# Gated linear attention with two FFNs: far keys and far queries from the PSUM transposes on VectorE instead of from SBUF copies on GpSimd

**Trace summary.** The page is one execution under the profiler, slowest core; times in us unless marked ns, Lnnn a source line. Parts: engine busy times, 40 slices in busy tenths (PEclk is TensorE's granted clock), DMA queues, the critical chain, the costliest instruction groups (busy, mean ns, idle before and its releaser), DMA issues.

```text
span 1090.1 us, 24080 instructions
## 1 busy us (share of the span) xinstructions
PE 960.9 (88%) x9864; PEld 940.0 (86%) x9864; DVE 636.9 (58%) x1159; ACT 423.6 (39%) x801; POOL 305.1 (28%) x360
## 2 busy tenths in 40 slices
PE   0035788889989999899899999999999999999998
PEld 0034688889989889898899999999999999999998
DVE  5628589687786886976864457634344343434343
ACT  1101435434435445444354555333333333333332
POOL 4235533353443533534431234310101010101000
PEclk9999899999999989999899999999999999999999
DMA  8572852724627329235333314100000000000000
GB/s 188 143 136 52 189 108 65 147 51 112 107 52 158 60 40 193 52 109 101 60 91 62 85 34 127 30 1 23 1 22 22 1 23 1 23 1 23 1 23 22
DMA packets 164910, 74.62 MB, mean 68 GB/s; under 512 B 132864, under 2 KB 150976, under 8 KB 164800
## 3 DMA queue, kind: packets, MB, share of 16 engines
q1 hardware_dynamic: 154576, 57.15, 23.5%
q10 hardware_dynamic: 10224, 15.93, 6.6%
HBM read 51.12 MB, written 20.74 MB: 66 GB/s over the span
## 4 chain that ended last, share of the span: by engine, by line
PE 51%; issue 1%; POOL 1%; ACT 1%; DVE 1%; ACTq 0%; POOLq 0%; DVEq 0%
PE acc_ps L481 8%; PE acc_ps L482 8%; PE acc_ps L483 8%; PE h_ps L483 8%; PE h_ps L482 8%; PE h_ps L481 8%; PE at_ps L441 1%; ACTq L222 0%; PE at_ps L430 0%; PE at_ps L411 0%; PE at_ps L399 0%; PE at_ps L383 0%; ACT g L623 0%; DVE g L771 0%; PE at_ps L406 0%
## 5 line engine op out<-in xcount | busy, mean ns | idle before, releaser
L771 DVE SCALAR_TENSOR_TENSOR g<-g,h_ps 128x384 f32<-128x384 f32 x256 | 141.3, 552 | 258.9 <-ACT g L628 163.8
L543 ACT ACTIVATE g_hi<-g 128x384 fp32r<-128x384 f32 x256 | 134.0, 524 | 175.5 <-DVE g L771 175.5
L481 PE MATMUL acc_ps<-g_hi,wb_hi 128*128 128x384 f32 x384 | 139.4, 363 | 5.9 <-DVE x_mid L801 3.6
L628 ACT ACTIVATE g<-h_ps,half_bias 128x384 f32<-128x384 f32 x128 | 74.5, 582 | 175.8 <-PE h_ps L483 175.8
L778 DVE TENSOR_TENSOR g_lo<-g,g_hi 128x384 fp32r<-128x384 f32 x128 | 114.6, 895 | 42.5 <-ACT g_hi L543 42.5
L482 PE MATMUL acc_ps<-g_lo,wb_hi 128*128 128x384 f32 x384 | 132.6, 345 | 0.8 <-issue 0.8
L481 PE MATMUL h_ps<-x_hi,wa_hi 128*128 128x384 f32 x384 | 131.0, 341 | 2.5 <-DVE g L771 2.5
L623 ACT ACTIVATE g<-h_ps,half_bias 128x384 f32<-128x384 f32 x128 | 74.2, 580 | 149.5 <-PE h_ps L483 125.8
L483 PE MATMUL acc_ps<-g_hi,wb_lo 128*128 128x384 f32 x384 | 132.3, 345 | 0.0
L482 PE MATMUL h_ps<-x_lo,wa_hi 128*128 128x384 f32 x384 | 130.0, 338 | 0.0
L483 PE MATMUL h_ps<-x_hi,wa_lo 128*128 128x384 f32 x384 | 129.8, 338 | 0.0
(11 more groups left out here) (105 smaller groups left out, 1774.9 us busy)
## 6 DMA issues: line engine op xcount, KB each, us to landing
pT<-d_p SPq DMA_DIRECT2D x32, 168.0 KB, 2.8
x_mid<-in_q ACTq DMA_DIRECT2D x32, 144.0 KB, 4.8
d_q<-x_mid SPq DMA_DIRECT2D x16, 288.0 KB, 2.7
d_k<-x_mid SPq DMA_DIRECT2D x16, 288.0 KB, 3.8
d_e<-prod SPq DMA_DIRECT2D x16, 288.0 KB, 3.0
tm<-d_q SPq DMA_DIRECT2D x64, 72.0 KB, 2.5
tm<-d_k SPq DMA_DIRECT2D x64, 72.0 KB, 2.7
kS<-d_e SPq DMA_DIRECT2D x64, 72.0 KB, 2.5
```

The source lines that it names most:

```text
L481: nc.tensor.matmul(out_ap, hi_l, hi_r, start=start, stop=False, skip_group_check=True)
L543: return nc.scalar.activation(dst, src, ACT.Copy, **kw)
L628: nc.scalar.activation(g[:, s % 2, :], h_ps[:, s % 2, 0:U], ACT.Relu, bias=half_bias[:, 1:2], scale=1.0).then_inc(s_sq, 1)
L771: nc.vector.scalar_tensor_tensor(g[:, s % 2, :], g[:, s % 2, :], ops[0], h_ps[:, s % 2, 0:U], ops[1], ops[2]).then_inc(s_g, 1)
```

**Timings so far.**

| | before |
|---|---|
| time, median of 3 runs | 1093.5 us (1087.01 to 1096.17) |
| profiled execution, its own time | 1091.9 us |
| its span | 1090.1 us |
| PE busy | 960.9 us (88%) |
| DVE (VectorE) busy | 636.9 us (58%) |
| ACT (ScalarE) busy | 423.6 us (39%) |
| POOL (GpSimd) busy | 305.1 us (28%) |
| mean granted TensorE clock | 0.982 |

**Reference program.**

```python
state = zeros((B, H, D, D))
for t in range(S):
    state = alpha[:, :, t, :, None] * state + einsum('bhd,bhe->bhde', k[:, :, t], v[:, :, t])
    y[:, :, t] = einsum('bhd,bhde->bhe', q[:, :, t], state)
x = y.transpose(0, 2, 1, 3).reshape(B * S, H * D)
h = x @ w_in                                    # first FFN
x = where(h >= 1, h, where(h <= -1, 0, (h + 1) ** 2 / 4)) @ w_out
h = x @ w2_in                                   # second FFN
out = (h * clip(h + 3, 0, 6) / 6) @ w2_out
```

**Patch.** The two products of `levels` move from GpSimd to VectorE, and take their operands from the transposes in PSUM instead of ScalarE's copies in SBUF. On VectorE they stand in slots 0, 3, 6 and 9 right behind the join of the FFN's gate and ahead of the rows of the unit being prepared. `kd` waits for the transposes of the keys, `q24` for ScalarE's copy of the queries. ScalarE's copy of the keys now waits for `kd`, and TensorE's additions wait for `q24`. The join of the gate itself is as before, with its result in SBUF.

```diff
@@ TensorE
     def additions(n):
                 pe.wait_ge(s_qT, n + 1)
+                pe.wait_ge(s_q24, n + 1)
...
     def products(n, k):
                 pe.wait_ge(s_kT, n + 1)
                 pe.wait_ge(s_kd, n + 1)
-                pe.wait_ge(s_q24, n + 1)
@@ ScalarE, dims
                 copy(qT[0:R, :], q_ps[0:R, 0:U]).then_inc(s_qT, 1)
-                act.wait_ge(s_T, 2 * n + 2)
+                act.wait_ge(s_kd, n + 1)
                 copy(kT[0:R, :], k_ps[0:R, 0:U]).then_inc(s_kT, 1)
@@ VectorE
+            def levels(n):
+                a, p = n // PAIRS, ORDER[n % PAIRS]
+                dve.wait_ge(s_tab, a + 1)
+                dve.wait_ge(s_T, 2 * n + 2)
+                if n:
+                    dve.wait_ge(s_score, n)
+                halves = k_ps[0:R, 0:U].rearrange("p (c s r) -> p c s r", c=CHUNKS, s=4)
+                by = G2[0:R, p].rearrange("p c (q o) -> p c q o", o=1).to_broadcast([R, CHUNKS, 2, ROWS])
+                nc.vector.tensor_tensor(kd[0:R, 0:CHUNKS * 24].rearrange("p (c s r) -> p c s r", c=CHUNKS, s=2),
+                                        halves[:, :, 0:2, :], by, ALU.mult).then_inc(s_kd, 1)
+                dve.wait_ge(s_qT, n + 1)
+                halves = q_ps[0:R, 0:U].rearrange("p (c s r) -> p c s r", c=CHUNKS, s=4)
+                by = Q2[0:R, p].rearrange("p c (q o) -> p c q o", o=1).to_broadcast([R, CHUNKS, 2, ROWS])
+                nc.vector.tensor_tensor(q24[0:R].rearrange("p c (s r) -> p c s r", s=2), halves[:, :, 2:4, :], by,
+                                        ALU.mult).then_inc(s_q24, 1)
...
             def attention(u, s):
+                if unit_ok(a) and s < 12 and s % 3 == 0:
+                    levels(n)
@@ GpSimd
-            def levels(n):
...
-                pool.wait_ge(s_kT, n + 1)
...
-                halves = kT[0:R, :].rearrange("p (c s r) -> p c s r", c=CHUNKS, s=4)
...
-                halves = qT[0:R, :].rearrange("p (c s r) -> p c s r", c=CHUNKS, s=4)
...
             def slot(u, s):
-                if unit_ok(a) and s < 12 and s % 3 == 0:
-                    levels(n)
```

More of the change, by code:

```diff
@@ L910, in tables @@
                 nc.gpsimd.tensor_tensor(Ct[:, :, :], Ft[:, :, :, 3], DT[:, :, :, 3], ALU.mult).then_inc(s_tab, 1)
-            def levels(n):
-                a, p = n // PAIRS, ORDER[n % PAIRS]
-                pool.wait_ge(s_tab, a + 1)
-                pool.wait_ge(s_kT, n + 1)
-                if n:
-                    pool.wait_ge(s_score, n)
-                halves = kT[0:R, :].rearrange("p (c s r) -> p c s r", c=CHUNKS, s=4)
[L919 to L922, removed]
-                halves = qT[0:R, :].rearrange("p (c s r) -> p c s r", c=CHUNKS, s=4)
-                by = Q2[0:R, p].rearrange("p c (q o) -> p c q o", o=1).to_broadcast([R, CHUNKS, 2, ROWS])
-                nc.gpsimd.tensor_tensor(q24[0:R].rearrange("p c (s r) -> p c s r", s=2), halves[:, :, 2:4, :], by,
-                                        ALU.mult).then_inc(s_q24, 1)
             def from_chunk(n):
```

**Estimate beforehand.** The prediction took TensorE to bound the kernel from about 130 to 610 us. From 1093.5 us it took 10 for idle time and 9 for the clock, about 1075; it predicted 1076 us, range 1061 to 1089.

**Effect.** Change in run time: -0.66%.

| | before | after |
|---|---|---|
| median of 20 runs each | 1095.84 us | 1088.22 us |
| ratio, 95% interval | | 0.9934 (0.991 to 0.9958) |
| span of the profiled execution | 1090.1 us | 1081.6 us |
| mean granted clock of that execution | 0.982 | 0.987 |
| DVE busy, same execution | 636.9 us | 647.9 us |

The change makes the kernel 0.7% faster, 7.6 us by the medians. The forecast was 1.6%, from 1093.5 to 1076 us: the sign was right, the size less than half.

A forecast was written before the change was run, and what follows sets the result against it.

The forecast's parts named there:

- The shape of the new wait: Third pair of each unit: with additions waiting for the far queries, TensorE's wait shrinks only from 2.43 to about 1.9 us.
- The first step that failed: TensorE's waits for far keys and far queries: six units at 1.5 us give 9 us, the prologue perhaps 1 more.
- The second step that failed: Behind each unit's long TensorE wait the low clock loses 3.1 us, about 18 over six units; half counted, 9 us.
- The relief of GpSimd: On VectorE, contention with 42 us of GpSimd work goes away, set against 20 us of work gained.
- VectorE's added work: VectorE gains 28 x 0.7 = 20 us of work from the two products; two slots of lag should cover it.
- The additions' new wait: Additions wait for the second product, whose bank they overwrite, starting at 387.8 instead of 385.93; scores start some 0.6 us earlier.
- ScalarE's copy of the keys come 0.5 us later: On ScalarE the copy of the keys comes about 0.5 us later; two slots between join and use should cover it.

**Why the prediction had the direction right and the size wrong.**

**The main cause.** In the third of the four pairs of each unit the far keys and the far queries are late on either engine, for they stand in an in-order queue behind other work: on GpSimd behind two decay products for the next unit, on VectorE behind four rows of such products, the gate's low part (g_lo) and its join. The change trades one queue for the other. TensorE's waits in the six third pairs were 3.31, 2.43, 2.52, 2.43, 2.52 and 2.43 us before and are 4.17, 1.70, 2.29, 1.96, 2.27 and 1.69 us after: 15.6 against 14.1 us. With the third pair's products put in the middle of VectorE's rows, and nothing else changed, the time fell from 1088.2 to 1076.8 us (ratio to the kernel before 0.9934 and 0.9858), and these waits were gone. With everything left on GpSimd and only its order changed, so that the same products come ahead of the decay products, the kernel before went from 1091.8 to 1080.8 us, more than the change gains (ratio 0.9896, 0.9875 to 0.9917; the early products on VectorE have 0.9818 to 0.9897). The engine matters little; the place in the queue does. Most of what these waits cost seems to be clock: with the early products the granted clock averages 0.993 over four executions, against 0.981 over the 20 of the change.

**The shape of the new wait was foreseen.** The prediction said that additions tied to the far queries would start about 1.9 us late in the third pair; they start 1.69 to 2.29 us late, but for the first unit, where it is 4.17. Both products took 0.34 us each with PSUM operands, against a forecast of 0.36.

**The first step that failed: idle time, 10 us expected, 4.0 came.** The prediction took 1.5 us of idle time off each of six units, 0.6 in the third pair and 1 in the first, and 1 us off the prologue. TensorE's idle times of at least 0.4 us between 125 us and the end of the first FFN sum to 34.5 us before and 30.5 after. The waits of 1 us in the first pair, 4.7 us in five units, vanished as forecast. The third pair gave 1.5 us in all instead of 3.6, and the second pair has a wait of 0.45 to 0.54 us in place of one of 0.5 to 0.6. In the first unit VectorE also has 2.20 us of a weight split in that queue, which the sum left out; its wait grew from 3.31 to 4.17 us. And part of what was saved came back behind the units' ends, where the waits for the accumulator's copies grew from 3.2 to 5.2 us.

**The second step that failed: the clock, 9 us expected, at most 4.7 came.** The prediction priced each fall at 3.1 us from a single unit, and counted on half of six, saying that its rows didn't tell. In the profiled executions the count came true, by luck: the clock holds in three units (granted clock 1.00 where it was 0.95, 0.95 and 0.95) and those are the units that gained 5.2, 5.0 and 4.3 us. But summed over stretches of 4 us the six falls cost 13.6 us before, four of them 1.7 each, and the three that are left cost 10.2, 3.4 each, because the unit chosen was one of the costly ones and the waits that still bring a fall now bring a longer one. With another 1.3 us less at other places, the loss went from 18.3 to 13.6 us. The two terms together, 4.0 and 4.7 us, come to 8.7, beside 8.5 us between the profiled spans.

But the profiled execution of the change is the fastest of its 20, at the highest granted clock, 0.987. Over all 20 the clock averages 0.981, and so it does over 26 executions of the kernel before, taken in later rounds. By span times one minus the clock, both lose 20.6 us on average. The mean spans are 1086.8 and 1091.1 us, 4.3 us apart, which is about the idle time alone. So the step that failed most is the clock: of its 9 us the averages show none. How much of the 7.6 us between the medians is clock can't be told, as the executions of the kernel before that stand beside the change have no clock on record.

**The relief of GpSimd was underrated, though not for its own sake.** The prediction set it off against VectorE's added work. With GpSimd made to do both products as well, into tiles that nobody reads, the kernel took 1093.7 us: no gain left over the kernel before. With the third pair's products moved ahead of the queue, the same load cost only about 1 us (1078.0 against 1076.8), less than the intervals can tell. It acts through the queue and the clock: g_lo took 2.57 us instead of 1.84 beside GpSimd's decay product, VectorE reached the third pair 0.7 us later, the waits grew from 1.96 and 2.29 to 2.44 and 2.99 us, and the clock fell twice more. Over all executions the clock averages 0.975 with the load and 0.981 without, 27.7 us lost against 20.6. The Trainium skill, "SBUF — State Buffer", section "Who interferes with whom", says that a VectorE instruction with two SBUF inputs contends with a GpSimd instruction that reads SBUF, while one with at most one SBUF input, outside the two-port modes, does not. The trace agrees: g_lo, with two SBUF inputs, takes 0.55 us with GpSimd idle and 2.57 beside a product of GpSimd's with SBUF inputs, ending 0.4 us behind it, and the join, with one operand in PSUM, takes 0.54 us beside a GpSimd product.

**The additions' new wait was seen but not priced.** The prediction named it and went on to count when the scores start. With the far queries made from the copy in SBUF, and the wait back in front of the scores, the change took 1076.3 us instead of 1088.2 (ratio 0.9842 instead of 0.9934): 0.92 us of additions run inside each long wait, and the second pair's short waits are gone. In the profiles the low clock cost the same, 13.7 and 13.6 us, but over all executions it averages 0.986 here and 0.981 in the change, so a part of this gain is clock too. This tie exists because the additions overwrite the bank that the product reads, so the operand taken straight from PSUM is itself a cost.

**What did not matter.** The prediction let ScalarE's copy of the keys come 0.5 us later; ScalarE stands up to 6.1 us before it, held by the far keys. With that copy made first the kernel took 1090.2 us, no better than the change. VectorE has 14 us more of busy time between 130 and 640 us (369.0 to 383.1), where the prediction had 20. No run shows it as a limit: with the products early on VectorE, TensorE waits 6.8 us on the accumulator's copies and 3.6 on g_lo, and with only GpSimd's order changed, where VectorE has nothing added, it waits 7.1 and 3.9. Only a wait of 4.1 us on ScalarE stands in the first of these alone, and its cause stays open.

**What stays open.** Why the clock fell in one of two like idle times, why the wait is longer in every other unit, how much of the measured gain is clock, and the 0.5% between the change and the variant with the keys copied first, whose clock averages 0.981 as well. The two good edits, the early products and the untied additions, were not run together.

**What to carry to other kernels.**

Before moving work to another engine, write down what stands ahead of it in both in-order queues at the slot where the consumer waits; if the old engine is idle just before, changing its order is the first thing to try, and here it was worth 11 us, against 7.6 for the move. Price a wait on TensorE with the clock that it brings down, from all of its occurrences and from the clocks of many executions, not from one. When an operand is taken from PSUM to save a copy, count what may no longer overwrite that bank.

**What the runs showed of the hardware.**

- The granted clock turned on small differences in idle time. Over the third pairs of five kernels (before, the change, the far queries from SBUF, the load kept, the keys copied first) the clock fell behind all 21 idle times of 2.07 us or more, behind one of the seven between 1.69 and 1.96, and behind neither of the two of 1.01 and 1.26 us. So 0.6 us more of waiting cost up to 3.4 us more of work. That is a count in this kernel's surroundings, not a rule: elsewhere the clock also fell behind a wait of 1.4 us.
- The granted clock differs between executions of one kernel. Over the 20 of the change it runs from 0.969 (span 1095.7 us) to 0.987 (1081.6 us). By a line through these 20 points, an estimate, the span grows by 0.7 us for each microsecond that span times one minus the clock grows. So a single profile can show a clock gain that the averages don't.
- The stretches behind these waits read 0.50 at the lowest and 1.00 before, with values between where a stretch holds both. The Trainium skill, "TensorE: Matmul & The Clock Gate", section "What's actually happening", has two states, 1.2 and 2.4 GHz, and the rows agree.
- g_lo, a subtraction over 128x384 elements, took between 0.55 and 2.57 us in the rows shown: 0.55 with GpSimd idle, 2.57 beside a GpSimd product of 2.65 us.
